# Local attention with the head slots on the partitions, and the heads turned by VectorE instead of TensorE

## Chip, core and metric

One Trainium2 chip, one core. The time is what the device takes for one execution of the program, in microseconds (us). The kernel before is given as the median of three runs.

## What is computed

The reference, cut to what matters: attention over chunks of 32 queries with 8 memory keys and a window of 56 keys, then two blocks of two matrix products each with a function between.

```python
# q, k, v: [4, 8, 768, 64]; mem_k, mem_v: [4, 8, 8, 64]
for c in range(nc):                                  # chunks of 32; 16 keys to the left, 8 to the right
    k_full = np.concatenate([mem_k, k_ctx], axis=2)
    scores = scale * np.matmul(q_c, k_full.transpose(0, 1, 3, 2))
    a = np.exp(scores - np.max(scores, axis=-1, keepdims=True))
    a = a / (np.sum(a, axis=-1, keepdims=True) + 1e-09)
    out[:, :, c_start:c_end] = np.matmul(a, v_full)
x = out.transpose(0, 2, 1, 3).reshape(B * S, H * D)  # 3072 x 512
h = x @ w_in;  x = np.maximum(0.01 * h, h) @ w_out   # first block, d_ff = 2048
h = x @ w_in2                                        # second block
P = a[0] + a[1]*h + a[2]*h**2 + a[3]*h**3
Q = 1.0 + abs(b[0])*abs(h) + abs(b[1])*h**2
out = (P / (Q + 1e-06)) @ w_out2
```

## The kernel before

**Tiles and phases.** The 3072 tokens are cut into 8 tiles of 384, each of 3 groups of 128 tokens (4 chunks of 32). Phase A computes the first block for each tile and, beside it, the attention of the next tile; phase B computes the second block. Every fp32 product of the blocks is three matmuls: high times high, low times high, high times low parts. In a tile, step f (16 of them, f counted from LAG = 3) is `gemm1` of f (12 matmuls of 384 columns, L412 to L414) and then `gemm2_a` of f - 3 (12 matmuls, L427 to L429). Two PSUM banks take the results of `gemm1` in turn.

**Attention inside the steps.** Group 0, 1, 2 of the next tile starts its scores at step 3, 7, 11. One step later come the transposes of the probabilities (L368), another later the values (L382), another later the turn of the heads (L392). TensorE does its part between `gemm1` and `gemm2_a` of that step. The waits for the next piece's inputs (`wait_scores`, which wants the heads of the group before saved in both parts, and `wait_values`) sit before the last three matmuls of `gemm1`. All of the loop's groups use the same two PSUM banks, 6 and 7.

- Scores: 32 matmuls of 64 rows by 32 columns, over pair of heads, head of the pair (par), chunk. The chunk chooses the output's strip of 32 partitions, par chooses the row half (64 of 128) and the bank. Eight heads lie as 4 pairs along the free axis.
- VectorE: maximum (L684), subtraction (L687), after ScalarE's exponential (L548) the sum (L694), the add of epsilon (L696) and the reciprocal (L699).
- Four TensorE transposes of the probabilities; ScalarE copies them to SBUF (L553); values, again 32 matmuls; VectorE multiplies by the reciprocal into SBUF (`normalise`, L705).
- `turn_heads`: four TensorE transposes (L392) give the heads with their features on the partitions, in PSUM. ScalarE copies them to the high part `x_hi` (L559), VectorE subtracts for the low part `x_lo` (L712), both after their own work for the step's product (L565, L571; L719, L722).

**The start.** The three groups of the first tile run before the loop with own banks and tiles (`first_att`), in orders written out by hand on each engine; TensorE fills the gaps with matmuls that nothing reads (`keep_warm`, L399). The first real matmul (L412) waits for the low part of the third group. GpSimd meanwhile splits each slice of the weights into high and low parts (L331, L334), for the first block until 80 us, for the second beside the last tile of phase A.

**Queues.** SP issues all DMAs: groups (L215, L221), weights (L232), intermediate results, in a fixed order with waits.

The step that the turn belongs to:

```python
gemm1(n0 + f, f % NF, ..., wait_for_next)
if f in SCORES_AT: scores(...)
if f in TRANSPOSE_AT: transpose_probs(...)
if f in VALUES_AT: values(...)
if f in TURN_AT: turn_heads(...)
gemm2_a(n0 + f - LAG, f - LAG, 0, t)
```

Of the kernel before, what the change touches and what calls it, by code (L numbers as in the profile page):

```python
# [25 lines left out]
F32 = mybir.dt.float32  # L26
F32R = mybir.dt.float32r
ALU = mybir.AluOpType
# [8 lines left out]
P = 128  # L37


PAIRS = HEADS // 2  # L40
CPG = P // CHUNK
TILE = 384
# [10 lines left out]
Q_W, K_W, V_W = PAIRS * P, PAIRS * CPG * KEYS, PAIRS * CPG * DH  # L53
# [12 lines left out]
TURN_AT = {f + 3: g for f, g in SCORES_AT.items()}  # L66


def build(nc, groups, weights, coef, ident_in, out):
# [16 lines left out]
    stats = sb("stats", [P, GPT, 4, HEADS], F32)  # L86
# [12 lines left out]
    probs_t = part(PAIRS * P)[0]  # L99
# [71 lines left out]
    def q_of(b, pair, par, c):  # L171
        at = pair * P + c * CHUNK
        return grp[b][DH * par:DH * (par + 1), at:at + CHUNK]

    def k_of(b, pair, par, c):
        at = Q_W + (pair * CPG + c) * KEYS
        return grp[b][DH * par:DH * (par + 1), at:at + KEYS]

    def v_of(b, pair, par, c):
        at = Q_W + K_W + (pair * CPG + c) * DH  # L180
        return grp[b][DH * par:DH * (par + 1), at:at + DH]

    class Att:


        def __init__(self, bank, probs, probs_t, st):
            self.bank, self.probs, self.probs_t = bank, probs, probs_t
            two = psum[:, bank:bank + 2, 0:PAIRS * KEYS]

            self.by_head = two.rearrange("p r (a k) -> p r a k", k=KEYS)  # L190
            self.turned = psum[:, bank, :].rearrange("p (a q) -> p a q", q=P)
            self.probs_v = probs.rearrange("p (a r k) -> p r a k", r=2, k=KEYS)
            self.probs_h = probs.rearrange("p (h k) -> p h k", k=KEYS)
            self.st = st
            self.max_v = st[:, 0, :].rearrange("p (a r) -> p r a", r=2)
            self.inv_v = st[:, 3, :].rearrange("p (a r) -> p r a", r=2)
# [9 lines left out]
    with nc.Block() as block:  # L206
# [139 lines left out]
        def _(pe):  # L346
# [8 lines left out]
            def scores(c, at):  # L355

                for pair in range(PAIRS):
                    for par in range(2):
                        for ch in range(CPG):
                            last = nc.tensor.matmul(  # L360
                                psum[CHUNK * ch:CHUNK * (ch + 1), at.bank + par, KEYS * pair:KEYS * (pair + 1)],
                                q_of(c % 2, pair, par, ch), k_of(c % 2, pair, par, ch), start=True, stop=True)
                last.then_inc(scores_ready, 1)

            def transpose_probs(g, at):
                pe.wait_ge(exp_ready, g + 1)
                for pair in range(PAIRS):
                    last = nc.tensor.transpose(psum[:, at.bank, P * pair:P * (pair + 1)],  # L368
                                               at.probs[:, P * pair:P * (pair + 1)], ident[:, :])
# [6 lines left out]
            def values(c, at):  # L376

                for pair in range(PAIRS):
                    for par in range(2):
                        for ch in range(CPG):  # L380
                            q0 = pair * P + ch * CHUNK
                            last = nc.tensor.matmul(  # L382
                                psum[CHUNK * ch:CHUNK * (ch + 1), at.bank + par, DH * pair:DH * (pair + 1)],
                                at.probs_t[DH * par:DH * (par + 1), q0:q0 + CHUNK],
                                v_of(c % 2, pair, par, ch), start=True, stop=True)
                last.then_inc(heads_ready, 1)

            def turn_heads(g, at):

                pe.wait_ge(normalised, g + 1)  # L390
                for pair in range(PAIRS):
                    last = nc.tensor.transpose(psum[:, at.bank, P * pair:P * (pair + 1)],  # L392
# [491 lines left out]
```

## Time and profile before

| what | value |
|---|---|
| median of three runs | 1173.3 us (1172.52 to 1176.18) |
| the profiled execution's own time | 1174.36 us |
| its span, first to last instruction | 1172.6 us |
| TensorE, matmuls busy | 1153.5 us, 98% of the span |
| TensorE, weight loads busy | 1080.6 us, 92% |
| VectorE busy | 724.7 us, 62% |
| ScalarE busy | 563.0 us, 48% |
| GpSimd busy | 130.0 us, 11% |
| granted clock of TensorE, mean | 0.999 of full speed |

The profile is of one execution. PE is TensorE's matmuls, PEld its weight loads, DVE VectorE, ACT ScalarE, POOL GpSimd, SP SyncE. L412 is line 412 of the kernel before. Matmuls are pipelined: the recorded duration of one is longer than the time from its start to the next one's, so TensorE's cost is read from start to start. The span is 1.8 us shorter than the time of the same execution.

### The profile page before, as it was taken

The numbers are of one execution on the slowest core, as the hardware profiler recorded it, in microseconds if no ns is written. First come the engines' busy times: TensorE is split into PE (matmuls) and PEld (weight loads), VectorE is DVE, ScalarE is ACT, GpSimd is POOL, SyncE is SP. The second block draws the span as 40 slices with busy tenths as digits, with TensorE's granted clock in tenths as the row PEclk, the third lists the DMA queues.
The fourth block names the chain that finished last, engine by engine and source line by source line (L and its number), as shares of the span: only waits on it lengthen the run. The fifth ranks groups of instructions, "written<-read, shape, count | busy, mean of one in ns | idle before, by whom it ended". The sixth has DMA issues, their size and how long they took to land.

```text
span 1172.6 us, 23562 instructions
## 1 busy us (share of the span) xinstructions
PE 1153.5 (98%) x9077; PEld 1080.6 (92%) x9077; DVE 724.7 (62%) x1363; ACT 563.0 (48%) x1154; POOL 130.0 (11%) x132
## 2 busy tenths in 40 slices
PE   8999999999999999999998999999999999999998
PEld 7999999999999999999997899999999899999996
DVE  4554434434334344433338888888887888888886
ACT  2323223232222232322225667676766767676765
POOL 5960000000000000000399000000000000000000
PEclk9999999999999999999999999999999999999999
DMA  7652212213122032200445102020200102020000
GB/s 284 206 162 80 66 46 101 73 40 109 61 100 69 23 127 64 82 19 2 175 131 154 44 1 82 1 81 1 82 1 31 52 0 81 0 81 1 28 1 28
DMA packets 24583, 81.19 MB, mean 69 GB/s; under 512 B 2848, under 2 KB 2976, under 8 KB 24480
## 3 DMA queue, kind: packets, MB, share of 16 engines
q1 hardware_dynamic: 24480, 79.77, 20.1%
q8 instruction: 70, 1.15, 0.4%
q14 instruction: 33, 0.27, 0.1%
HBM read 60.89 MB, written 18.87 MB: 68 GB/s over the span
## 4 chain that ended last, share of the span: by engine, by line
PE 94%; DVE 2%; issue 1%; DMA 1%; ACT 0%; POOL 0%; SPq 0%; DVEq 0%; ACTq 0%
PE psum L412 15%; PE psum L414 15%; PE psum L413 15%; PE psum L427 8%; PE psum L429 7%; PE psum L428 7%; PE psum L446 7%; PE psum L447 7%; PE psum L445 7%; PE psum L382 1%; PE psum L360 1%; PE psum L392 1%; PE psum L368 1%; PE psum L399 1%; DMA raw<-weights_in 1%
## 5 line engine op out<-in xcount | busy, mean ns | idle before, releaser
L412 PE MATMUL psum<-x_hi,w_hi 128*128 128x384 f32 x1024 | 343.7, 336 | 1.4 <-issue 1.4
L414 PE MATMUL psum<-x_hi,w_lo 128*128 128x384 f32 x1024 | 344.0, 336 | 0.0
L413 PE MATMUL psum<-x_lo,w_hi 128*128 128x384 f32 x1024 | 343.0, 335 | 0.0
L719 DVE TENSOR_TENSOR scratch<-psum,scratch 128x384 f32<-128x384 f32 x128 | 71.4, 558 | 273.2 <-ACT scratch L565 272.5
L565 ACT ACTIVATE scratch<-psum 128x384 f32<-128x384 f32 x128 | 63.0, 492 | 291.3 <-PE psum L414 290.3
L412 PEld LDWEIGHTS psum<-x_hi,w_hi 128*128 128x128 f32 x1024 | 192.3, 188 | 8.0 <-issue 2.2
L413 PEld LDWEIGHTS psum<-x_lo,w_hi 128*128 128x128 f32 x1024 | 192.2, 188 | 5.4
L414 PEld LDWEIGHTS psum<-x_hi,w_lo 128*128 128x128 f32 x1024 | 192.2, 188 | 0.0
L427 PE MATMUL psum<-g_hi,w_hi 128*128 128x384 f32 x512 | 179.4, 350 | 0.1
L428 PE MATMUL psum<-g_lo,w_hi 128*128 128x384 f32 x512 | 171.7, 335 | 0.0
L429 PE MATMUL psum<-g_hi,w_lo 128*128 128x384 f32 x512 | 171.6, 335 | 0.0
L445 PE MATMUL psum<-w_hi,g_hi 128*128 128x512 f32 x384 | 150.0, 391 | 8.6 <-DVE g_lo L728 7.4
L447 PE MATMUL psum<-w_hi,g_lo 128*128 128x512 f32 x384 | 151.9, 396 | 0.0
L446 PE MATMUL psum<-w_lo,g_hi 128*128 128x512 f32 x384 | 151.6, 395 | 0.0
L585 ACT ACTIVATE scratch<-psum,cf 128x384 f32<-128x384 f32 x128 | 74.6, 583 | 148.6 <-PE psum L414 147.2
L742 DVE SCALAR_TENSOR_TENSOR scratch<-scratch,cf 128x384 f32<-128x384 f32 x128 | 81.7, 638 | 76.6 <-ACT scratch L586 76.5
L722 DVE TENSOR_TENSOR g_lo<-scratch,g_hi 128x384 fp32r<-128x384 f32 x128 | 78.9, 616 | 74.7 <-ACT g_hi L571 74.7
L571 ACT CAST g_hi<-scratch 128x384 fp32r<-128x384 f32 x128 | 65.7, 513 | 81.0 <-DVE scratch L719 81.0
L331 POOL TENSOR_SCALAR w_hi<-raw 128x512 fp32r<-128x512 f32 x64 | 44.8, 700 | 509.9 <-DMA raw<-weights_in 509.9
L427 PEld LDWEIGHTS psum<-g_hi,w_hi 128*128 128x128 f32 x512 | 96.2, 188 | 4.0 <-issue 0.4
L428 PEld LDWEIGHTS psum<-g_lo,w_hi 128*128 128x128 f32 x512 | 96.3, 188 | 0.0
L429 PEld LDWEIGHTS psum<-g_hi,w_lo 128*128 128x128 f32 x512 | 96.1, 188 | 0.0
(59 smaller groups left out, 1442.5 us busy)
## 6 DMA issues: line engine op xcount, KB each, us to landing
scratch<-groups_in SPq DMA_DIRECT2D x24, 768.0 KB, 5.1
raw<-weights_in SPq DMA_DIRECT2D x64, 256.0 KB, 2.7
scratch<-groups_in SPq DMA_DIRECT2D x24, 512.0 KB, 4.0
x_hi_scratch<-x_hi SPq DMA_DIRECT2D x8, 768.0 KB, 3.7
x_lo_scratch<-x_lo SPq DMA_DIRECT2D x8, 768.0 KB, 5.6
x_hi<-x_hi_scratch SPq DMA_DIRECT2D x8, 768.0 KB, 4.4
x_lo<-x_lo_scratch SPq DMA_DIRECT2D x8, 768.0 KB, 5.9
out<-scratch SPq DMA_DIRECT2D x24, 256.0 KB, 2.2
```

Source lines behind the costliest of these rows:

```text
L412: nc.tensor.matmul(bank, hi, x_hi[:, b, k, :], start=(k == 0), stop=False)
L413: nc.tensor.matmul(bank, hi, x_lo[:, b, k, :], start=False, stop=False)
L414: last = nc.tensor.matmul(bank, lo, x_hi[:, b, k, :], start=False, stop=(k == KT - 1))
L427: nc.tensor.matmul(bank, hi, g_hi[:, f % G_RING, :], start=(f == 0), stop=False)
L428: nc.tensor.matmul(bank, hi, g_lo[:, f % G_RING, :], start=False, stop=False)
L429: last = nc.tensor.matmul(bank, lo, g_hi[:, f % G_RING, :], start=False, stop=(f == NF - 1))
L445: nc.tensor.matmul(bank, hi, w_hi[:, f, 1, :], start=(f == 0), stop=False)
L446: nc.tensor.matmul(bank, hi, w_lo[:, f, 1, :], start=False, stop=False)
L447: last = nc.tensor.matmul(bank, lo, w_hi[:, f, 1, :], start=False, stop=(f == NF - 1))
L585: nc.scalar.activation(absb, h, ACT.Abs, scale=cf[:, 4:5])
L722: nc.vector.tensor_tensor(g_lo[:, f % G_RING, :], leaky[f % 2], g_hi[:, f % G_RING, :].bitcast(F32), ALU.subtract).then_inc(g_lo_ready, 1)
L742: nc.vector.scalar_tensor_tensor(quad[c], h2, cf[:, 6:7], absb, ALU.mult, ALU.add).then_inc(quad_ready, 1)
```

## The change

Heads are numbered as 2 sets of 4 slots. The slot chooses the strip of 32 partitions, and the chunks now lie along the free axis. In scores the row half is (slot + set) mod 2 and the bank is the set. In the values the row half is the chunk's parity and so is the bank, and each matmul writes its 64 columns as two runs of 32. After the multiplication VectorE's transpose of 32x32 blocks puts the heads into SBUF, in `probs_t`, with the features on the partitions, in another order than before; the rows of the first weight matrix are put into that order on the host. ScalarE's copy and VectorE's subtraction read the heads from SBUF. TensorE's `turn_heads` is gone. At the start there are 4 and 14 warming matmuls where 2, 4 and 8 stood between the turns, and VectorE saves the low part of group 1 before it multiplies group 2. The diff, cut to its core:

```diff
 
-PAIRS = HEADS // 2
+SETS, SLOTS = 2, 4
 CPG = P // CHUNK
+DHALVES = DH // CHUNK
...
-TURN_AT = {f + 3: g for f, g in SCORES_AT.items()}
+SAVE_AT = {f + 3: g for f, g in SCORES_AT.items()}
...
-    stats = sb("stats", [P, GPT, 4, HEADS], F32)
+    stats = sb("stats", [P, GPT, 5, HEADS], F32)
...
-    def q_of(b, pair, par, c):
-        at = pair * P + c * CHUNK
-        return grp[b][DH * par:DH * (par + 1), at:at + CHUNK]
-
-    def k_of(b, pair, par, c):
-        at = Q_W + (pair * CPG + c) * KEYS
-        return grp[b][DH * par:DH * (par + 1), at:at + KEYS]
-
-    def v_of(b, pair, par, c):
...
+
+    def half_of(st, j):
+        return (j + st) % 2
+
+    def q_of(b, st, j, c):
+        at = (2 * st + j // 2) * P + c * CHUNK
+        r0 = DH * half_of(st, j)
+        return grp[b][r0:r0 + DH, at:at + CHUNK]
+
+    def k_of(b, st, j, c):
+        at = Q_W + ((2 * st + j // 2) * CPG + c) * KEYS
+        r0 = DH * half_of(st, j)
+        return grp[b][r0:r0 + DH, at:at + KEYS]
+
+    def v_of(b, st, j, cp, c2):
+        at = Q_W + K_W + ((st * 2 + cp) * SLOTS + j) * DH
+        return grp[b][DH * c2:DH * (c2 + 1), at:at + DH]
...
-            two = psum[:, bank:bank + 2, 0:PAIRS * KEYS]
-
-            self.by_head = two.rearrange("p r (a k) -> p r a k", k=KEYS)
-            self.turned = psum[:, bank, :].rearrange("p (a q) -> p a q", q=P)
-            self.probs_v = probs.rearrange("p (a r k) -> p r a k", r=2, k=KEYS)
-            self.probs_h = probs.rearrange("p (h k) -> p h k", k=KEYS)
-            self.st = st
-            self.max_v = st[:, 0, :].rearrange("p (a r) -> p r a", r=2)
-            self.inv_v = st[:, 3, :].rearrange("p (a r) -> p r a", r=2)
...
+            self.heads_t = probs_t
+
+            self.scores = psum[:, bank:bank + 2, 0:CPG * KEYS].rearrange("p s (c k) -> p s c k", k=KEYS)
+
+            self.values = psum[:, bank:bank + 2, 0:2 * SETS * DH].rearrange("p e (x r) -> p e x r", r=CHUNK)
+            self.values_at = psum[:, bank:bank + 2, 0:2 * SETS * DH].rearrange(
+                "p e (s h c r) -> p e s h c r", s=SETS, h=DHALVES, r=CHUNK)
+            self.probs_s = probs.rearrange("p (s c k) -> p s c k", s=SETS, k=KEYS)
+            self.probs_k = probs.rearrange("p (a e k) -> p a e k", e=2, k=KEYS)
+            self.heads = probs.rearrange("p (e x r) -> p e x r", e=2, r=CHUNK)
+            self.heads_tv = probs_t.rearrange("p (e k n) -> p e k n", e=2, k=KT)
+            self.max_v = st[:, 0, :].rearrange("p (s c) -> p s c", s=SETS)
+            self.sums = st[:, 1, :]
+            self.sums_v = st[:, 1, :].rearrange("p (e a) -> p a e", e=2)
+            self.safe = st[:, 2, :]
+            self.safe_v = st[:, 2, :].rearrange("p (b c) -> p b c", c=2)
+
+            self.inv = st[:, 3:5, :].rearrange("p a n -> p (a n)")
+            self.inv_v = self.inv.rearrange("p (b h c) -> p b h c", h=DHALVES, c=2)
+            self.inv_b = self.inv.rearrange("p (e x) -> p e x", e=2)
...
             def scores(c, at):
 
-                for pair in range(PAIRS):
-                    for par in range(2):
-                        for ch in range(CPG):
+                for cc in range(CPG):
+                    col = (cc % 2) * 2 + cc // 2
+                    for st in range(SETS):
+                        for j in range(SLOTS):
                             last = nc.tensor.matmul(
-                                psum[CHUNK * ch:CHUNK * (ch + 1), at.bank + par, KEYS * pair:KEYS * (pair + 1)],
-                                q_of(c % 2, pair, par, ch), k_of(c % 2, pair, par, ch), start=True, stop=True)
+                                psum[CHUNK * j:CHUNK * (j + 1), at.bank + st, KEYS * col:KEYS * (col + 1)],
+                                q_of(c % 2, st, j, cc), k_of(c % 2, st, j, cc), start=True, stop=True)
                 last.then_inc(scores_ready, 1)
...
                 pe.wait_ge(exp_ready, g + 1)
-                for pair in range(PAIRS):
-                    last = nc.tensor.transpose(psum[:, at.bank, P * pair:P * (pair + 1)],
-                                               at.probs[:, P * pair:P * (pair + 1)], ident[:, :])
+                for a in range(2 * SETS):
+                    last = nc.tensor.transpose(psum[:, at.bank, P * a:P * (a + 1)],
+                                               at.probs[:, P * a:P * (a + 1)], ident[:, :])
                 last.then_inc(transposed, 1)
...
             def values(c, at):
 
-                for pair in range(PAIRS):
-                    for par in range(2):
-                        for ch in range(CPG):
-                            q0 = pair * P + ch * CHUNK
-                            last = nc.tensor.matmul(
-                                psum[CHUNK * ch:CHUNK * (ch + 1), at.bank + par, DH * pair:DH * (pair + 1)],
-                                at.probs_t[DH * par:DH * (par + 1), q0:q0 + CHUNK],
-                                v_of(c % 2, pair, par, ch), start=True, stop=True)
+                for st in range(SETS):
+                    for cp in range(2):
+                        for c2 in range(2):
+                            for j in range(SLOTS):
+                                q0 = (st * 2 + cp) * P + j * CHUNK
+                                last = nc.tensor.matmul(
+                                    at.values_at[CHUNK * j:CHUNK * (j + 1), c2, st, :, cp, :],
+                                    at.probs_t[DH * c2:DH * (c2 + 1), q0:q0 + CHUNK],
+                                    v_of(c % 2, st, j, cp, c2), start=True, stop=True)
                 last.then_inc(heads_ready, 1)
-
-            def turn_heads(g, at):
-
-                pe.wait_ge(normalised, g + 1)
-                for pair in range(PAIRS):
-                    last = nc.tensor.transpose(psum[:, at.bank, P * pair:P * (pair + 1)],
-                                               at.probs[:, P * pair:P * (pair + 1)], ident[:, :])
-                last.then_inc(turned, 1)
...
                             transpose_probs(g0 + TRANSPOSE_AT[f], loop_att[TRANSPOSE_AT[f]])
                         if f in VALUES_AT:
                             values(c0 + VALUES_AT[f], loop_att[VALUES_AT[f]])
-                        if f in TURN_AT:
-                            turn_heads(g0 + TURN_AT[f], loop_att[TURN_AT[f]])
                     gemm2_a(n0 + f - LAG, f - LAG, 0, t)
...
             first_scores(2)
             keep_warm(2)
             first_values(1)
-            turn_heads(0, first_att[0])
-            keep_warm(2)
+            keep_warm(4)
             first_values(2)
-            turn_heads(1, first_att[1])
-            keep_warm(4)
-            turn_heads(2, first_att[2])
-            keep_warm(8)
+            keep_warm(14)
             pe.wait_ge(x_ready, GPT)
...
                 act.wait_ge(turned, g + 1)
                 if t is not None and gi == 0:
                     act.wait_ge(y_stored, 32 * t + 1)
-                nc.scalar.copy(x_hi[:, b, :, P * gi:P * (gi + 1)], at.turned).then_inc(xh_ready, 1)
+                to = x_hi[:, b, :, P * gi:P * (gi + 1)].rearrange("p k (e n) -> p e k n", e=2)
+                nc.scalar.copy(to, at.heads_tv).then_inc(xh_ready, 1)
...
                 edge = None
                 if tp == 0 and gi == 0:
-                    edge = at.by_head[0:CHUNK, :, :, N_MEM:N_MEM + LEFT]
+                    edge = at.scores[:, :, 0, N_MEM:N_MEM + LEFT]
                 if tp == 1 and gi == GPT - 1:
-                    edge = at.by_head[P - CHUNK:P, :, :, KEYS - RIGHT:KEYS]
+                    edge = at.scores[:, :, CPG - 1, KEYS - RIGHT:KEYS]
                 if edge is not None:
...
-                nc.vector.tensor_reduce(at.max_v, at.by_head, AX.X, ALU.max).then_inc(maxima_ready, 1)
+                nc.vector.tensor_reduce(at.max_v, at.scores, AX.X, ALU.max).then_inc(maxima_ready, 1)
 
                 dve.wait_ge(maxima_ready, g + 1)
-                nc.vector.tensor_tensor(at.probs_v, at.by_head,
-                                        at.max_v.unsqueeze(3).broadcast_to([P, 2, PAIRS, KEYS]),
+                nc.vector.tensor_tensor(at.probs_s, at.scores,
+                                        at.max_v.unsqueeze(3).broadcast_to([P, SETS, CPG, KEYS]),
                                         ALU.subtract).then_inc(shifted, 1)
 
             def sum_rows(g, at):
 
                 dve.wait_ge(exp_ready, g + 1)
-                nc.vector.tensor_reduce(at.st[:, 1, :], at.probs_h, AX.X, ALU.add).then_inc(sums_ready, 1)
+                nc.vector.tensor_reduce(at.sums_v, at.probs_k, AX.X, ALU.add).then_inc(sums_ready, 1)
                 dve.wait_ge(sums_ready, 3 * g + 1)
-                nc.vector.tensor_scalar(at.st[:, 2, :], at.st[:, 1, :], SUM_EPS, None, ALU.add
+                nc.vector.tensor_scalar(at.safe, at.sums, SUM_EPS, None, ALU.add
                                         ).then_inc(sums_ready, 1)
                 dve.wait_ge(sums_ready, 3 * g + 2)
-                nc.vector.reciprocal(at.st[:, 3, :], at.st[:, 2, :]).then_inc(sums_ready, 1)
+                nc.vector.reciprocal(at.inv_v, at.safe_v.unsqueeze(2).broadcast_to([P, 4, DHALVES, 2])
+                                     ).then_inc(sums_ready, 1)
 
             def normalise(g, at):
 
                 dve.wait_ge(heads_ready, g + 1)
                 dve.wait_ge(sums_ready, 3 * g + 3)
-                nc.vector.tensor_tensor(at.probs_v, at.by_head,
-                                        at.inv_v.unsqueeze(3).broadcast_to([P, 2, PAIRS, DH]),
+                nc.vector.tensor_tensor(at.heads, at.values,
+                                        at.inv_b.unsqueeze(3).broadcast_to([P, 2, 8, CHUNK]),
                                         ALU.mult).then_inc(normalised, 1)
+
+            def turn_heads(g, at):
+
+                dve.wait_ge(normalised, g + 1)
+                nc.vector.transpose(at.heads_t, at.probs).then_inc(turned, 1)
 
             def save_heads_low(g, gi, b, at):
                 dve.wait_ge(xh_ready, g + 1)
-                cols = slice(P * gi, P * (gi + 1))
-                nc.vector.tensor_tensor(x_lo[:, b, :, cols], at.turned, x_hi[:, b, :, cols].bitcast(F32),
-                                        ALU.subtract).then_inc(x_ready, 1)
+                to = x_lo[:, b, :, P * gi:P * (gi + 1)].rearrange("p k (e n) -> p e k n", e=2)
+                hi = x_hi[:, b, :, P * gi:P * (gi + 1)].rearrange("p k (e n) -> p e k n", e=2)
+                nc.vector.tensor_tensor(to, at.heads_tv, hi.bitcast(F32), ALU.subtract).then_inc(x_ready, 1)
...
                             sum_rows(g0 + TRANSPOSE_AT[f], loop_att[TRANSPOSE_AT[f]])
                         if f in VALUES_AT:
                             normalise(g0 + VALUES_AT[f], loop_att[VALUES_AT[f]])
-                        if f in TURN_AT:
-                            save_heads_low(g0 + TURN_AT[f], TURN_AT[f], (tp + 1) % 2, loop_att[TURN_AT[f]])
+                            turn_heads(g0 + VALUES_AT[f], loop_att[VALUES_AT[f]])
+                        if f in SAVE_AT:
+                            save_heads_low(g0 + SAVE_AT[f], SAVE_AT[f], (tp + 1) % 2, loop_att[SAVE_AT[f]])
...
             sum_rows(0, first_att[0])
             sum_rows(1, first_att[1])
             normalise(0, first_att[0])
+            turn_heads(0, first_att[0])
             shift_scores(2, 2, 0, 0, first_att[2])
             normalise(1, first_att[1])
+            turn_heads(1, first_att[1])
             save_heads_low(0, 0, 0, first_att[0])
             sum_rows(2, first_att[2])
+            save_heads_low(1, 1, 0, first_att[1])
             normalise(2, first_att[2])
-            save_heads_low(1, 1, 0, first_att[1])
+            turn_heads(2, first_att[2])
             save_heads_low(2, 2, 0, first_att[2])
...
+    slots = np.array([[SLOTS * (p // 2) + 2 * (p % 2) + (r + p // 2) % 2 for r in range(2)] for p in range(HEADS // 2)])
+    qg = q.reshape(BATCH, HEADS, n_groups, P, DH)[:, slots].transpose(0, 3, 2, 5, 1, 4)
+    kg = windows(k, mem_k)[:, slots].transpose(0, 3, 2, 6, 1, 4, 5)
+    vg = windows(v, mem_v).reshape(BATCH, SETS, SLOTS, n_groups, 2, 2, KEYS, DH).transpose(0, 3, 4, 6, 1, 5, 2, 7)
...
-    weights = np.concatenate([slices(inputs["moe_w_in"], inputs["moe_w_out"]),
+    w_in = inputs["moe_w_in"].reshape(SETS, SLOTS, DHALVES, CHUNK, D_FF).transpose(0, 2, 1, 3, 4).reshape(D_MODEL, D_FF)
+    weights = np.concatenate([slices(w_in, inputs["moe_w_out"]),
                               slices(inputs["moe2_w_in"], inputs["moe2_w_out"])])
```

## Rows read from the trace of the kernel before

**Rows 1.** The page: busy time and share by engine; granted clock; the chain by engine.
```profile
PE 1153.5 (98%) x9077; PEld 1080.6 (92%) x9077; DVE 724.7 (62%) x1363; ACT 563.0 (48%) x1154; POOL 130.0 (11%) x132
...
PEclk9999999999999999999999999999999999999999
...
PE 94%; DVE 2%; issue 1%; DMA 1%; ACT 0%; POOL 0%; SPq 0%; DVEq 0%; ACTq 0%
```

**Rows 2.** Groups by shape: count, busy us, mean ns, idle before; small matmuls of TensorE.
```profile
L360 PE MATMUL psum<-scratch 64*32 64x64 f32 x1536 | 20.6, 224 | 1.2 <-DMA scratch<-groups_in 1.2
L382 PE MATMUL psum<-scratch 64*32 64x64 f32 x1472 | 19.7, 224 | 0.7 <-DMA scratch<-groups_in 0.4 <-ACT scratch L553 0.3
...
L392 PE MATMUL psum<-ident,scratch 128*128 128x128 f32 x88 | 13.2, 273 | 0.0
```

**Rows 3.** Timeline of TensorE, 47 to 50 us: start, duration, instruction; one turn.
```profile
47.65 0.33 PE L412 MATMUL psum<-x_hi,w_hi 128*128 128x384 f32 x1
...
48.51 0.34 PE L414 MATMUL psum<-x_hi,w_lo 128*128 128x384 f32 x1
48.69 0.60 PE L392 MATMUL psum<-ident,scratch 128*128 128x128 f32 x4
...
49.66 0.34 PE L427 MATMUL psum<-g_hi,w_hi 128*128 128x384 f32 x1
```

**Rows 4.** Timeline of TensorE's weight loads at 33.8 us: one block of scores.
```profile
33.78 0.70 PEld L360 LDWEIGHTS psum<-scratch 64*32 64x32 f32 x64 [0.25 <-issue]
```

**Rows 5.** Timeline, 121 to 129 us: one group's multiplication, copy, low part, last gemm1 matmuls.
```profile
121.81 0.68 DVE L705 TENSOR_TENSOR scratch<-psum,stats 128x512 f32<-128x512 f32 x1
...
126.36 0.58 ACT L559 CAST x_hi<-psum 128x512 fp32r<-128x512 f32 x1
...
126.97 0.69 DVE L712 TENSOR_TENSOR x_lo<-psum,x_hi 128x512 fp32r<-128x512 f32 x1
...
128.73 0.33 PE L412 MATMUL psum<-x_hi,w_hi 128*128 128x384 f32 x1
```

**Rows 6.** Lines L722 and L696 in a stretch: ns min/median/max; busy us.
```profile
L722 DVE TENSOR_TENSOR g_lo<-scratch,g_hi x12: 558/946/1636, 29.3 to 74.7; 128x384 fp32r<-128x384 f32 x12
...
28.00:80.00 52.00, 11.77 (x12) 1.00 0.61 202
...
L722 DVE TENSOR_TENSOR g_lo<-scratch,g_hi x101: 557/559/561, 85.1 to 557.3; 128x384 fp32r<-128x384 f32 x101
...
L696 DVE TENSOR_SCALAR stats<-stats x2: 545/896/1247, 42.3 to 62.3; 128x8 f32<-128x8 f32 x2
```

**Rows 7.** Timeline, 19 to 26 us: the end of the start, as far as named.
```profile
19.04 0.69 DVE L705 TENSOR_TENSOR first<-psum,stats 128x512 f32<-128x512 f32 x1 [2.38 <-PE psum L382]
...
20.80 0.68 DVE L694 TENSOR_REDUCE stats<-first 128x8 f32<-128x512 f32 x1
...
21.25 0.86 PE L382 MATMUL psum<-scratch 64*32 64x64 f32 x64 [0.39 <-DMA scratch<-groups_in]
...
21.51 0.18 DVE L696 TENSOR_SCALAR stats<-stats 128x8 f32<-128x8 f32 x1
21.72 0.20 DVE L699 RECIPROCAL stats<-stats 128x8 f32<-128x8 f32 x1
...
22.14 0.69 DVE L705 TENSOR_TENSOR first<-psum,stats 128x512 f32<-128x512 f32 x1 [0.22 <-PE psum L382]
...
23.59 1.64 PE L399 MATMUL psum<-g_hi 128*128 128x384 f32 x8
...
23.87 0.59 ACT L559 CAST x_hi<-psum 128x512 fp32r<-128x512 f32 x1 [0.56 <-PE psum L392]
24.49 0.69 DVE L712 TENSOR_TENSOR x_lo<-psum,x_hi 128x512 fp32r<-128x512 f32 x1 [0.45 <-ACT x_hi L559]
...
25.23 0.44 PE L412 MATMUL psum<-x_hi,w_hi 128*128 128x384 f32 x1
```

**Rows 8.** Waits: who waited for whom, us in all, times, longest us.
```profile
PE psum L445 <- DVE g_lo L728: 7.4, 6, 2.2
```

More of the change, by code:

```diff
@@ L52 @@
 STEPS_A = TILES * NF
-Q_W, K_W, V_W = PAIRS * P, PAIRS * CPG * KEYS, PAIRS * CPG * DH
+Q_W, K_W, V_W = HEADS * P // 2, HEADS * CPG * KEYS // 2, HEADS * CPG * DH // 2
 GRP_W = Q_W + K_W + V_W
@@ L98, in build @@
     probs = part(HEADS * KEYS)[0]
-    probs_t = part(PAIRS * P)[0]
+    probs_t = part(HEADS * P // 2)[0]
     scaled = part(TILE)[0]
@@ L169, in build @@
     o_saved = S("o_saved")
-    def q_of(b, pair, par, c):
-        at = pair * P + c * CHUNK
-        return grp[b][DH * par:DH * (par + 1), at:at + CHUNK]
-    def k_of(b, pair, par, c):
-        at = Q_W + (pair * CPG + c) * KEYS
-        return grp[b][DH * par:DH * (par + 1), at:at + KEYS]
-    def v_of(b, pair, par, c):
-        at = Q_W + K_W + (pair * CPG + c) * DH
-        return grp[b][DH * par:DH * (par + 1), at:at + DH]
+    def half_of(st, j):
[11 more added lines that the diff above has]
+        return grp[b][DH * c2:DH * (c2 + 1), at:at + DH]
     class Att:
@@ L628, in tile_a @@
                             save_probs_t(g0 + TRANSPOSE_AT[f], loop_att[TRANSPOSE_AT[f]])
-                        if f in TURN_AT:
-                            save_heads(g0 + TURN_AT[f], TURN_AT[f], (tp + 1) % 2, loop_att[TURN_AT[f]], t)
+                        if f in SAVE_AT:
+                            save_heads(g0 + SAVE_AT[f], SAVE_AT[f], (tp + 1) % 2, loop_att[SAVE_AT[f]], t)
                 save_y_high(t, tp)
@@ L794, in tile_a @@
                             normalise(g0 + VALUES_AT[f], loop_att[VALUES_AT[f]])
-                        if f in TURN_AT:
-                            save_heads_low(g0 + TURN_AT[f], TURN_AT[f], (tp + 1) % 2, loop_att[TURN_AT[f]])
+                            turn_heads(g0 + VALUES_AT[f], loop_att[VALUES_AT[f]])
+                        if f in SAVE_AT:
+                            save_heads_low(g0 + SAVE_AT[f], SAVE_AT[f], (tp + 1) % 2, loop_att[SAVE_AT[f]])
                 save_y_low(t, tp)
@@ L859, in windows @@
         full = np.concatenate([m, ctx], axis=3)
-        return full.reshape(BATCH, PAIRS, 2, n_groups, CPG, KEYS, DH)
-    qg = q.reshape(BATCH, PAIRS, 2, n_groups, P, DH).transpose(0, 3, 2, 5, 1, 4)
-    kg = windows(k, mem_k).transpose(0, 3, 2, 6, 1, 4, 5)
-    vg = windows(v, mem_v).transpose(0, 3, 2, 5, 1, 4, 6)
+        return full.reshape(BATCH, HEADS, n_groups, CPG, KEYS, DH)
+    slots = np.array([[SLOTS * (p // 2) + 2 * (p % 2) + (r + p // 2) % 2 for r in range(2)] for p in range(HEADS // 2)])
+    qg = q.reshape(BATCH, HEADS, n_groups, P, DH)[:, slots].transpose(0, 3, 2, 5, 1, 4)
+    kg = windows(k, mem_k)[:, slots].transpose(0, 3, 2, 6, 1, 4, 5)
+    vg = windows(v, mem_v).reshape(BATCH, SETS, SLOTS, n_groups, 2, 2, KEYS, DH).transpose(0, 3, 4, 6, 1, 5, 2, 7)
     groups = np.concatenate([a.reshape(GROUPS, P, -1) for a in (qg, kg, vg)], axis=2)
```

## The prediction

> **What bounds the kernel now.** I read the page's busy shares first, then its chain, then the groups by shape, then the timeline stretch by stretch. The page has TensorE busy 98% of the span, and puts 94% of the chain that ended last on it, at a granted clock in the top tenth all through; VectorE is busy 62% [rows 1]. So what TensorE doesn't have to do comes off the time, and what VectorE is given costs nothing unless TensorE comes to wait for it. The places where it can are the start, where nothing else is ready, and the wait for the saved heads before each group's scores. A tie within 0.3% (3.5 us) is what I call no change. The profiled execution took 1174.36 us around a span of 1172.6, 1.06 us above the median 1173.3; I sum against it and take the same difference off the median.
>
> **What goes from TensorE.** In the loops 21 groups of 128 tokens turn their heads with four transposes each, 84 in all; the 88 of the row hold four of the start's as well [rows 2]. What they cost is read from start to start. In the plain stretch five large matmuls take 0.86 us (47.65 to 48.51), 0.172 each. From the last one before the transposes (48.51) to the fourth behind (49.66) there are 1.15 us, where four plain steps would be 0.69. The rest, 0.46 us, is the price of one group: transposes, and the slower spacing just after them [rows 3]. 21 x 0.46 = **9.7 us** comes off, and since TensorE never waits there, all of it. The three groups before the loop are told below.
>
> **Small matmuls, reordered.** Scores stay 32 matmuls of 64 rows by 32 columns (64 records), values too. Before, four in a row use one half of the rows while the output strip moves; now the scores' row half alternates with the strip. Both orders visit the eight pairs of half and strip once in each eight matmuls. Values keep their order, but write two runs of 32 columns instead of one of 64. Scores and values now take the same time, 224 ns each and 64 in the same block, though they read quite different operands [rows 2], which is what a rate set by this rotation would give. I take 0. The ends: an eighth less of the 0.70 us block [rows 4], one of the eight positions, 0.09 us a group, so -1.8 us; and both halves in turn where they now overlap, so that the block is there twice, 21 x 0.70 = +14.7 us. The second is a rival. The strided output has no row; a slower write of it is counted with that rival. The Trainium skill, "PSUM — Partial Sum Buffer", Specifications (TRN2), says that a non-contiguous pattern in PSUM slows matmuls significantly; by that the values' block would grow, and no row here shows such a pattern being written by a matmul.
>
> **What VectorE gets.** One 128x512 transpose per group, SBUF to SBUF. No row has one. The nearest is VectorE's pass over the same 512 columns, the multiplication just ahead of it, 0.68 us [rows 5], and I take that; the ends are 0.5 and twice it, 1.4. In the loop it is covered: the multiplication ends at 122.5, ScalarE copies the heads at 126.36 behind its own step's work, so up to 3.8 us of transpose cost nothing. VectorE's low part ends at 127.66; the scores' wait sits before the last three gemm1 matmuls, at 128.73 [rows 5], or 128.27 without the turn. There is 0.6 us of room left, so what is late next in the loop is nothing. ScalarE's copy and the reciprocal with 16 results in place of 8 stay under the same cover, and the edge mask is the same number of instructions.
>
> **The subtraction of the low part.** It read PSUM and SBUF and now reads SBUF twice. A VectorE subtraction of this kind takes 559 ns when GpSimd is idle, but 946 in the median and up to 1636 while GpSimd splits the first weights (until 80 us) [rows 6]; the twelve of that stretch sum to 11.77 us, which makes 0.98 each, +0.42, and at most +1.08. The add of epsilon shows it too: 545 and 1247 ns in the stretch, where it took 0.18 us at 21.51 [rows 6, 7]. [...] In the first tile of the loop a hold of up to 1.08 us can outlast the 0.6 us of room before the next scores, for the two groups that others follow: I put +0.2 us.
>
> **The start.** Now TensorE's first real matmul goes at 25.23, behind multiplication (2), TensorE's transposes, ScalarE's copy and VectorE's low part (2), in turn [rows 7]. The new VectorE queue from the end of multiplication (1) at 19.73: turn (1) 0.70 with its gap; low (0) 0.69 + 0.42 + 0.03 = 1.14; sum, epsilon and reciprocal of (2) 1.13 as now (20.80 to 21.92), plus 0.42 for the epsilon add held by GpSimd; low (1) 1.14; multiplication (2) 0.71, which stood at 22.14 and now starts at 24.3; turn (2) 0.69; ScalarE's copy with both handovers 0.70; low (2) 1.11 and 0.05 to TensorE. The sum is 7.79, so 27.5, **+2.3 us** against 25.23 [rows 7]. Everything behind is TensorE's own work and moves with it. Ends: without any hold by GpSimd 25.8 (+0.6); with the four at their longest (1.08) and both turns doubled, 31.5 (+6.3). Values (2) end at 22.1; the 14 warming matmuls behind them, at the 0.19 us of the eight at 23.59 (1.64 less the last one's tail, over seven), fill until 24.7 [rows 7], so TensorE then idles 2.8 us; the longest wait that VectorE causes it now is 2.2 us, with the granted clock still at its upper level, 2.4 GHz [rows 1, 8]. If it fell for a few microseconds, that would add one or two.
>
> **Sum.** -9.7 + 0 + 0.2 + 2.3 = -7.2 us: 1167.2 for a profiled execution like the one shown, **1166.1** as the median.
>
> **Rivals.** *TensorE takes the two row halves in turn when they write one bank.* Before, row half and bank went together (bank + par); now each set of four scores alternates halves within a bank. If they can't write together, scores lose their overlap: +14.7 us, so 1166.1 + 14.7 = 1180.8, slower. It decides against the change from 7.2 / 21 = 0.34 us more per group on, and a slower values' write would count there too. For it: no row of before has the pattern. Against: in the old order too, different strips write a bank at the same time, and nothing suggests that the bank is what they share. The Trainium skill, "TensorEngine Tiling (Array Packing)", Gotcha 1, says just this, that different row tiles cannot access the same PSUM bank simultaneously; no run so far shows it. I give it 7%.
> *The start grows more.* All four held instructions at their longest, or a doubled transpose, or a clock that falls in the wait: 1.4 to 4 us more, 1167.5 to 1170.1. For it: the spread in rows 6; against: it needs several at once. 13%, half of it inside no change.
> *The transposes were hidden.* If TensorE's time for them is filled by something else, only the additions stay: 1173.3 + 2.5 = 1175.8, no change. Against it the spacing of rows 3. 4%.
> The forecast's own case has 76%.
>
> **How the numbers follow.** The time is that of the likeliest case. Its bounds: below, the start without holds (-1.7) and most of what the scores can give (-1.5): 1162.9; above, +1.7 for the start and for slower half switches, and the second rival's part: 1170.0. That leaves out the first and third rivals and the worst starts. Faster by over 0.3% is below 1169.8: the forecast's case and half of the second rival, and little more: 0.84. Slower is the first rival with a rest for things unseen, 0.07. The same is what is left, 0.09.
>
> **What would show it.** In the profile after: no transposes behind the multiplication on TensorE, four fewer per group; the spacing of rows 3 unbroken; the scores' block still 0.70 us for 64 records, 1.4 if the first rival holds; a VectorE transpose of 0.6 to 0.8 us, and no TensorE wait for the low part in the loop after 80 us; low parts of 0.7 to 1.8 us before 80 and 0.69 after; the first gemm1 matmul near 27.5; the second half of the kernel unchanged in length. Wrong would be a first matmul before 25.2, a scores' block that changed by over 0.1, or TensorE waiting each group.

## The result, and the profile after

The changed kernel takes 1169.62 us, the median of 20 runs (1166.43 to 1174.19), against 1173.33 us of 20 runs of the kernel before (1171.92 to 1177.7). The ratio is 0.9967, interval 0.9955 to 0.9978: 3.9 us faster (2.6 to 5.3), where 7.2 us were forecast. It lies just inside the stated range. The profiled execution took 1169.97 us around a span of 1168.2 us.

The page of the changed kernel, answering to [rows 1]:

```profile
PE 1145.4 (98%) x8985; PEld 1073.1 (92%) x8985; DVE 743.9 (64%) x1387; ACT 564.8 (48%) x1154; POOL 134.0 (11%) x132
...
PEclk9999999999999999999999999999999999999999
...
PE 95%; DVE 2%; issue 1%; DMA 1%; ACT 0%; DVEq 0%; ACTq 0%
```

TensorE has less to do by 8 us (1153.5 before), the span is shorter by only 4.4. Its groups by shape, answering to [rows 2]; `L379` is scores, `L402` values, `L720` the new transpose, `L726` the low part, `L706` the reciprocal:

```profile
L379 PE MATMUL psum<-scratch 64*32 64x64 f32 x1536 | 20.6, 224 | 1.9 <-DMA scratch<-groups_in 1.9
L402 PE MATMUL psum<-scratch 64*32 64x64 f32 x1472 | 19.9, 225 | 3.1 <-DMA scratch<-groups_in 2.8 <-ACT scratch L559 0.2
L726 DVE TENSOR_TENSOR x_lo<-scratch,x_hi 128x512 fp32r<-128x512 f32 x23 | 17.1, 741 | 0.7 <-ACT x_hi L566 0.7
...
L720 DVE STREAM_TRANSPOSE scratch<-scratch 128x512 f32<-128x512 f32 x22 | 15.6, 711 | 0.8
...
L706 DVE RECIPROCAL stats<-stats 128x16 f32<-128x16 f32 x24 | 6.1, 253 | 0.8
```

Scores and values keep their 224 to 225 ns with 64 records in the same block, the line of TensorE's turn is gone, and one VectorE transpose takes 711 ns.

Where the time came from is read first from the chain of waits: the starts of the scores of two groups that follow each other in one tile (start, us, instruction). Kernel before, then the changed one:

```profile
109.85 0.79 PE psum L360 x53
...
129.41 0.79 PE psum L360 x53
```

```profile
110.50 0.79 PE psum L379 x53
...
129.58 0.79 PE psum L379 x53
```

19.56 us became 19.08, so 0.48 to 0.49 us per group and some 10.2 us for 21 groups. Then the first matmul of the second phase, as the line's records give it (ns min/median/max, first and last start), before and after:

```profile
L445 PE MATMUL psum<-w_hi,g_hi x384: 387/389/505, 631.6 to 1167.6; 128*128 128x512 f32 x192
```

```profile
L457 PE MATMUL psum<-w_hi,g_hi x384: 387/389/632, 623.4 to 1163.5; 128*128 128x512 f32 x192
```

Phase B begins 8.2 us earlier (631.6, 623.4), but its last such matmul comes only 4.1 us earlier (1167.6, 1163.5). Taken matmul by matmul, the lead over the kernel before falls in two places: by 1.2 us near 640 and by 2.9 us near 906. The first real matmul went from 25.23 to 27.70. So phase A behaves as forecast to a microsecond (+2.5 at the start, -10.6 behind it), and **4.1 us are lost again in phase B, whose code was not touched**.

The start in the changed kernel, VectorE and TensorE only (`L411` warming matmuls, `L726` low parts, `L703` the add of epsilon):

```profile
19.24 0.76 PE L411 MATMUL psum<-g_hi 128*128 128x384 f32 x3
...
19.55 0.88 DVE L726 TENSOR_TENSOR x_lo<-scratch,x_hi 128x512 fp32r<-128x512 f32 x1
...
21.06 0.52 DVE L703 TENSOR_SCALAR stats<-stats 128x8 f32<-128x8 f32 x1
...
21.79 0.89 DVE L726 TENSOR_TENSOR x_lo<-first,x_hi 128x512 fp32r<-128x512 f32 x1
...
22.85 1.01 PE L402 MATMUL psum<-scratch 64*32 64x64 f32 x64 [2.84 <-DMA scratch<-groups_in]
...
23.79 4.08 PE L411 MATMUL psum<-g_hi 128*128 128x384 f32 x14
...
26.02 0.88 DVE L726 TENSOR_TENSOR x_lo<-scratch,x_hi 128x512 fp32r<-128x512 f32 x1 [0.69 <-ACT x_hi L566]
...
27.70 0.34 PE L424 MATMUL psum<-x_hi,w_hi 128*128 128x384 f32 x1
```

TensorE has nothing from 20.0 to 22.85, because the values of the third group land late in this execution. The 14 warming matmuls behind take 4.08 us, so the first real matmul waits for them: the last low part had ended at 26.90. The stretches (length, busy time by engine, then the granted clock as a share of full speed, the transfers' share and GB/s) say why, here and in the first steps of phase B:

```profile
24.00:27.50 3.50, 3.50 (x13) 3.50 (x14) 2.17 (x3) 0.62 (x1) 3.33 (x4) 0.60 1.01 404
...
612.00:638.00 26.00, 20.12 (x105) 17.98 (x104) 23.61 (x31) 15.96 (x32) 25.09 (x23) 1.00 0.49 157
638.00:642.00 4.00, 4.00 (x13) 3.26 (x13) 4.00 (x8) 2.03 (x4) 1.44 (x1) 0.60 0.88 352
```

The granted clock was 0.60 in the first and the third of these, a mean over a part at each of its two levels, 1.2 and 2.4 GHz. The kernel before had 1.00 in the same step of phase B with TensorE busy as little, 19.6 of 26 us:

```profile
620.00:646.00 26.00, 19.62 (x103) 17.53 (x102) 23.60 (x30) 15.98 (x32) 24.53 (x22) 1.00 0.53 170
```

Last, VectorE just behind the second phase's loop jump, and the stretches around it with the transfers' share and GB/s at the end:

```profile
903.50 0.61 DVE L767 SCALAR_TENSOR_TENSOR scratch<-scratch,cf,psum 128x384 f32<-128x384 f32 x1
907.60 0.56 DVE L771 SCALAR_TENSOR_TENSOR scratch<-scratch 128x384 f32<-128x384 f32 x1 [3.49 <-issue]
```

```profile
902.00:904.00 2.00, 1.28 (x7) 0.98 (x6) 1.97 (x4) 1.33 (x4) 0.00 (x0) 1.00 0.98 381
904.00:906.00 2.00, 2.00 (x9) 1.31 (x7) 0.11 (x1) 0.71 (x2) 0.00 (x0) 1.00 0.81 339
906.00:908.00 2.00, 0.05 (x1) 0.00 (x0) 0.40 (x1) 0.00 (x0) 0.00 (x0) 1.00 0.04 9
```

VectorE stands for 3.49 us between two instructions for neither of which the profile shows a wait (`issue`), and TensorE has 0.05 us of work in 2. Nothing in [rows 8] answers to this. At the same jump the kernel before has as many transfers and no such pause; its TensorE waits 0.71 us:

```profile
910.00:912.00 2.00, 1.29 (x6) 1.11 (x7) 2.00 (x6) 1.65 (x4) 0.00 (x0) 1.00 1.01 415
```

### The profile page after: what moved, and what is told of

Same layout as the page of the kernel before. It is cut to its first block, busy times and chain, and to the rows that moved or that the text cites. A ratio compares the mean times of both kernels' runs of the same rounds, so it can differ in the third digit from the quotient of the medians.

```text
span 1168.2 us, 23402 instructions
## 1 busy us (share of the span) xinstructions
PE 1145.4 (98%) x8985; PEld 1073.1 (92%) x8985; DVE 743.9 (64%) x1387; ACT 564.8 (48%) x1154; POOL 134.0 (11%) x132
## 4 chain that ended last, share of the span: by engine, by line
PE 95%; DVE 2%; issue 1%; DMA 1%; ACT 0%; DVEq 0%; ACTq 0%
PE psum L424 15%; PE psum L426 15%; PE psum L425 15%; PE psum L439 8%; PE psum L441 7%; PE psum L440 7%; PE psum L458 7%; PE psum L459 7%; PE psum L457 7%; PE psum L379 2%; PE psum L402 2%; DMA scratch<-groups_in 1%; PE psum L411 1%; PE psum L387 1%; DVE scratch L761 1%
## 5 line engine op out<-in xcount | busy, mean ns | idle before, releaser
L349 POOL TENSOR_SCALAR w_hi<-raw 128x512 fp32r<-128x512 f32 x64 | 48.4, 757 | 499.8 <-DMA raw<-weights_in 499.8
```

## The experiments

Theories for the missing 3.3 us: *A*, chance, which either kernel meets; *B*, the new start brings half-clock stretches; *place*, VectorE's pause depends on where its code lies. All times are compared with the kernel before on the same chip; its median was 1174.3, 1173.3 and 1175.1 us in the three sets.

### The two kernels again (`before_again`, `after_again`)

No edit.

> The kernel before once more, unchanged, for a second profile and the granted clock of each run. Theory A (the change does in phase A what was forecast, and its gain is lost again to stretches at half clock and to one late code fetch of VectorE, which come by chance to either kernel): this kernel too shows runs with a mean clock below 0.998, and they are slower by about 1.7 us for each 0.0015 of clock; its first real matmul varies by some 1.5 us with the landing of the third group's values. Theory B (the new start brings them): clocks of 0.999 and over in nearly all its runs, first real matmul near 25.2 again.

> The changed kernel once more, unchanged. Theory A: the loop's part is the same to 0.1 us (scores to scores 19.08 us in place of 19.56), the half-clock stretches are at other places or missing. Theory B: again TensorE idles near 20 to 23 us, a half-clock stretch follows right behind it, and the first real matmul is near 27.7. If VectorE's 3.5 us pause at 904 us is set by the place of its code, it comes again; if it is chance, not.

Before: 1173.4 us, ratio 1.0 (0.9985 to 1.0014), first real matmul at 24.4, no pause. Changed: 1170.83 us, ratio 0.9964 (0.9948 to 0.998), scores to scores 19.09 us, first real matmul at 27.55, and VectorE's pause again at the same instruction, 3.2 us. The granted clock, as a mean over an execution, averages 0.9965 over the changed kernel's ten runs and 0.9986 over the other's ten. So the pause belongs to the changed kernel, and theory A falls for it. For the clock it falls in part only. The lower level comes more often in the changed kernel, but the kernel before meets it too: one of its ten runs had a mean of 0.997 and took 1177.5 us, and 19 more on the same chip averaged 0.9982. The changed kernel's runs spread with the clock, from 1164.9 us at 1.000 to 1172.2 at 0.995. The start of `after_again`:

```profile
19.22 1.69 DVE L726 TENSOR_TENSOR x_lo<-scratch,x_hi 128x512 fp32r<-128x512 f32 x1
...
21.47 2.70 PE L411 MATMUL psum<-g_hi 128*128 128x384 f32 x14
...
21.54 1.24 DVE L703 TENSOR_SCALAR stats<-stats 128x8 f32<-128x8 f32 x1
...
25.91 1.58 DVE L726 TENSOR_TENSOR x_lo<-scratch,x_hi 128x512 fp32r<-128x512 f32 x1 [0.68 <-ACT x_hi L566]
...
27.55 0.69 PE L424 MATMUL psum<-x_hi,w_hi 128*128 128x384 f32 x1 [3.38 <-DVE x_lo L726]
```

```profile
27.50:31.00 3.50, 3.45 (x11) 3.45 (x12) 0.00 (x0) 0.00 (x0) 3.22 (x4) 0.51 0.99 394
```

Here the values came in time, and the queue told in the prediction is bare: the low parts are held by GpSimd (1.69 and 1.58 us in place of 0.69), the add of epsilon too (1.24), TensorE waits 3.4 us and starts its real work at 0.51 of the clock. The stretch at 638 us is missing here; another stands right behind the pause:

```profile
908.00:912.00 4.00, 3.46 (x12) 3.46 (x13) 4.00 (x9) 2.02 (x4) 0.00 (x0) 0.57 0.01 2
```

With it the pause costs 4.0 us of the lead over the kernel before, where it cost 2.9 in the first profile.

### The turn alone (`no_turn`)

```diff
-                                        ALU.mult).then_inc(normalised, 1)
+                                        ALU.mult).then_inc(turned, 1)
...
-                        if f in TURN_AT:
-                            turn_heads(g0 + TURN_AT[f], loop_att[TURN_AT[f]])
```

> The kernel before without the four TensorE transposes that turn the heads, and nothing in their place, so its heads go on unturned. If they are on the path, scores to scores falls by 0.46 to 0.48 us per group and phase A's 21 groups by 9.7 to 10.1 us; the start falls by up to 1 us, so the time is 10 to 11 us below before: what the change could bring at most by this part. If they were hidden, under 3 us.

1163.79 us, ratio 0.9913 (0.9886 to 0.994): 10.2 us, first real matmul at 23.54, phase B unchanged. Its scores, from the chain:

```profile
126.18 0.79 PE psum L360 x53
...
145.33 0.79 PE psum L360 x53
```

19.15 us, 0.41 per group or 8.6 us for 21; most of the rest is the start. The transposes were on the path. The remaining 0.08 per group comes from elsewhere.

### The transpose twice (`twice_turned`)

```diff
                 dve.wait_ge(normalised, g + 1)
+                if twice:
+                    nc.vector.transpose(at.heads_t, at.probs).then_inc(turned_once, 1)
+                    dve.wait_ge(turned_once, g - 2)
                 nc.vector.transpose(at.heads_t, at.probs).then_inc(turned, 1)
```

> The changed kernel with VectorE's transpose issued twice per group in the loop. If the 0.71 us is covered, nothing moves: the same time within 0.3 percent and scores to scores 19.08 us. If VectorE is late for the next scores, each of 14 groups that another follows in its tile pays up to 0.7 us, 10 us in all.

Its extra transposes and its scores:

```profile
L722 DVE STREAM_TRANSPOSE scratch<-scratch 128x512 f32<-128x512 f32 x21 | 15.0, 712 | 0.7
```

```profile
110.22 0.79 PE psum L380 x53
...
129.30 0.79 PE psum L380 x53
```

The second transpose costs nothing in the loop: 19.08 us still. But the kernel was faster than the changed one with one transpose, 1165.19 us, ratio 0.9932 (0.9907 to 0.9958), where the same time was expected, and had no pause in phase B. That was the hint that the place of VectorE's code matters.

### Row half equal to the set (`half_is_set`)

```diff
     def half_of(st, j):
-        return (j + st) % 2
+        return st
```

> The changed kernel with the scores' row half equal to the set (four matmuls in a row on one half, one half per bank), the host's packing of q and k changed with it. Without its turn the kernel before takes 19.15 us from scores to scores, the changed one 19.07. If the alternation of halves gives these 0.08 us, this run shows 19.15; if they come from elsewhere (the values' shape, VectorE's and ScalarE's part), it stays 19.07. If a bank shared by both halves cost anything, it would be below 19.07. The time moves by under 2 us, VectorE's pause at 904 us stays.

1169.87 us, ratio 0.9969 (0.9952 to 0.9987). From the chain:

```profile
110.93 0.79 PE psum L379 x53
...
130.00 0.79 PE psum L379 x53
```

19.07 us: the alternation neither gives nor costs anything, and a bank that both halves write costs nothing either.

### TensorE kept busy at the start (`fill_wait`)

```diff
-            first_values(2)
-            keep_warm(14)
+            first_values(2, warm=11)
+            keep_warm(24)
```

> The changed kernel with 8 more warming matmuls ahead of values (2) and 10 more behind them. Theory C (the start leaves TensorE idle for 2 to 3 us twice, and a stretch of 3.4 us at half clock follows, which costs up to 1.7 us): no half-clock stretch before 40 us, the first real matmul at 27 to 28 as before, scores to scores of the first two groups as later, median 1 to 2 us lower. If the stretches have nothing to do with the idle, they stay and the median too.

TensorE in the timeline, and one stretch:

```profile
22.78 0.86 PE L402 MATMUL psum<-scratch 64*32 64x64 f32 x64 [1.80 <-DMA scratch<-groups_in]
23.57 4.43 PE L411 MATMUL psum<-g_hi 128*128 128x384 f32 x24
27.84 0.33 PE L424 MATMUL psum<-x_hi,w_hi 128*128 128x384 f32 x1
```

```profile
24.00:28.00 4.00, 4.00 (x25) 4.00 (x24) 1.80 (x3) 0.62 (x1) 3.83 (x5) 1.00 1.01 366
```

The values came as late as in the changed kernel's profile (22.78), but now the clock stays at 1.00, and 24 warming matmuls take hardly more than 14 did. 1168.22 us, ratio 0.9954 (0.994 to 0.9969), mean clock over the runs 0.998. That is 1.4 to 2.6 us under the two medians of the changed kernel; the intervals overlap, so the clock at the start is shown by the profile, and its price in time is not shown apart from the noise.

### VectorE's order at the start (`both_start`)

```diff
-            save_heads_low(0, 0, 0, first_att[0])
             sum_rows(2, first_att[2])
-            save_heads_low(1, 1, 0, first_att[1])
+            save_heads_low(0, 0, 0, first_att[0])
             normalise(2, first_att[2])
             turn_heads(2, first_att[2])
+            save_heads_low(1, 1, 0, first_att[1])
```

Ahead of values (2) it has the 11 warming matmuls of `fill_wait` too.

> The changed kernel with 8 more warming matmuls ahead of values (2), and on VectorE the sum of group 2 ahead of the low part of 0, and the low part of 1 behind the turn of 2. Queue theory (VectorE's order sets the first real matmul): it goes near 25.5 in place of 27.6, and the median falls by 2 us and by what the clock gives, 2 to 4 us in all. If the landing of the third group's values sets it, it stays above 27.

First real matmul at 26.51, 1 us and not 2 earlier: low (0) was held for a whole microsecond (1.68 us), the two at the end for 0.4 each. 1168.23 us, ratio 0.9949 (0.9932 to 0.9967), no faster than `fill_wait`. Both theories were half right. The profiled execution was the slowest of its five, 1172.56 us: behind VectorE's pause TensorE ran at the lower level for almost 7 us.

```profile
908.00:915.00 7.00, 6.52 (x19) 6.00 (x20) 5.75 (x12) 4.30 (x9) 0.00 (x0) 0.52 0.00 0
```

### VectorE's code moved (`shift16`, `before_shift12`)

```diff
             dve.sem_inc(yl_saved, KT)
+            for _ in range(16):
+                dve.sem_inc(spare, 1)
```

> The changed kernel with 16 semaphore increments that nobody waits for at the head of VectorE's program, so that all its later code lies 16 instructions further on. If the 3.2 to 3.5 us pause of VectorE at 904 us is set by where its code lies, it is gone or at another instruction, and the median is about 2.9 us lower, as it was with the transpose issued twice; if the pause is of the change itself, it stays.

> The kernel before with 12 semaphore increments that nobody waits for at the head of VectorE's program: by the instructions recorded, the changed kernel's VectorE code for the second phase lies 12 further on than in the kernel before (3 at the start, 6 in the loop, 3 in the tail). Place theory: the pause of 3.2 to 3.5 us just behind the second phase's loop jump, which the kernel before never showed, appears here too, and the median is 2 to 3 us above the kernel before. If the pause belongs to something else in the change (its waits, its timing against the transfers), this run equals the kernel before.

`shift16` took 1165.74 us, ratio 0.9934 (0.9911 to 0.9956), 3.9 to 5.1 us under the changed kernel's medians where 2.9 were expected. The same two instructions in it, with no pause:

```profile
903.62 0.61 DVE L768 SCALAR_TENSOR_TENSOR scratch<-scratch,cf,psum 128x384 f32<-128x384 f32 x1
904.15 0.55 DVE L772 SCALAR_TENSOR_TENSOR scratch<-scratch 128x384 f32<-128x384 f32 x1
```

The start is as bad as before in it (first real matmul at 27.48 behind 3.48 us of waiting, clock 0.53 from 27.5 to 31), and still its runs average a granted clock of 0.9978.

And the kernel before, its VectorE code moved by 12 as the change moves it:

```profile
910.38 0.61 DVE L755 SCALAR_TENSOR_TENSOR scratch<-scratch,cf,psum 128x384 f32<-128x384 f32 x1
914.59 0.56 DVE L759 SCALAR_TENSOR_TENSOR scratch<-scratch 128x384 f32<-128x384 f32 x1 [3.61 <-issue]
```

The pause of 3.61 us is there, at the same place, and the clock falls behind it:

```profile
916.00:920.00 4.00, 4.00 (x15) 3.86 (x15) 3.73 (x8) 2.52 (x6) 0.00 (x0) 0.57 0.00 0
```

1178.33 us, ratio 1.0032 (1.0014 to 1.005), slower by 3.8 us, where 2 to 3 were expected. Until then this execution had run as the kernel before does: first real matmul at 25.26, phase B's first at 631.5. Its eight runs average a clock of 0.9971, the kernel before beside them 0.9985, though its start is the old one. So the place of VectorE's code alone brings the pause to one kernel and takes it from the other, and part of what the clock costs comes with it. That it is the fetch of code that comes late behind the loop jump is the plainest reading, and argued only. The transfers alone don't make it: they were at 339 to 381 GB/s at the pause, but at 415 in the kernel before, which has none.

### Together (`fill_shift`, `combined`)

The edits of `fill_wait` and `shift16`; and VectorE's order of `both_start` with 11 and 20 warming matmuls and the 16 increments.

> The changed kernel with the warming matmuls of fill_wait and the 16 increments of shift16. If the two losses are separate they add up: no pause at 904 us, no half-clock stretch before 40 us, the median 2.9 us under fill_wait's, near 1165, ratio near 0.993.

> The changed kernel with VectorE's order of both_start, 8 more warming matmuls ahead of values (2) and 6 more behind, and the 16 increments. First real matmul 1 us before that of the changed kernel, near 26.5, no pause at 904 us, no half-clock stretch before 40 us: the median near 1164, ratio 0.992, faster than both kernels. That is the change's forecast (7.2 us) with a little more, if the two losses were what was missing.

`fill_shift`: 1164.0 us of four runs, ratio 0.9905 (0.989 to 0.9921), better than expected. `combined`: 1166.38 us of five, ratio 0.9928 (0.9914 to 0.9942), first real matmul at 25.97, near its forecast ratio, 2.4 us above its forecast time. Neither shows the pause or a clock under 1.00 before 40 us. Both beat both kernels; which of the two is the better stays open, since their intervals overlap and the profiled executions stand the other way round (1167.72 and 1166.11 us).

## Why the forecast was right, and where it was short

- **The turn on TensorE** was sized at 0.46 us per group, 9.7 in all. Taken out alone it gave 0.41 (8.6 for 21 groups), with all of the change 0.49 (10.2). Right in kind and within 0.05 per group; that the whole came out above 9.7 and not below is luck.
- **The reordered small matmuls** at 0: right by `half_is_set` and by the 224 ns. The first rival, the row halves in turn, falls; so does a slower strided write, at least for runs of 32 columns. The 0.08 us that the change gives beside the turn stays open: in `no_turn` the large matmuls just behind a block of small ones are 0.18 us apart for a few, in the changed kernel 0.174, and no run says why. Such small steps come without a change on TensorE too: in `before_shift12` the distance is 19.61 us, in the kernel before 19.56.
- **VectorE's transpose** at 0.68 us (measured 0.71) and covered in the loop: right, by `twice_turned` with room for a second.
- **The low part held by GpSimd**: right in kind. In the first tile of the loop one distance from scores to scores was 19.46 us in the profile of the changed kernel in place of 19.07, and up to 20.25 in `both_start`; the 0.2 us put there was too little by up to 1 us.
- **The start** at 27.5: measured 27.70, 27.55, 27.48. In the first of these the late transfer and warming matmuls at the fallen clock made it, in the second the queue as told, with longer holds. Right in size, by luck in the first; and for the clock the prediction had named the idle (2.8 us) and its price ("one or two") but left it out of the sum. That is the first step that failed: TensorE does fall to its lower level there, in the changed kernel's profiles each time, and `fill_wait` gets it back. It is about half of the clock that the change loses: the runs average 0.9965 for the changed kernel, 0.998 with the start filled, 0.9978 with the pause gone (`shift16`), 0.999 with both (`fill_shift`).
- **Phase B unchanged in length** was the step that failed most. Its code was the same, but VectorE's pause cost 2.9 us there (TensorE's lead over the kernel before falls from 7.0 to 4.1 us across it), and 4.0 us in `after_again`, where the clock fell behind it. It fell so in three of the six profiles with the pause (`after_again`, `both_start`, `before_shift12`). This is a price that no row of before could show, because the kernel before hasn't got the pause until its code is moved.
- A half-clock stretch at 638 us took 1.2 us more in the profile. It stood in the changed kernel's first profile but not in `after_again`, in six of its variants and in `before_shift12`, not in the two profiles of the kernel before, nor in `no_turn` and `twice_turned`. TensorE is busy only about three quarters of that part in every kernel; what decides it is open, and no run was made for it. In `before_shift12` it cost nothing: where TensorE of the kernel before waits 2.19 us for VectorE, up to 646 us, it waits 0.66 us there.

Put together: -7.2 forecast, -0.7 by the larger gain in the loop, +2.9 by the pause, and 1 to 2 by the clock at the start and in phase B (an estimate: the part of it is not measured by itself), gives -3 to -4; measured -3.9. The second rival (a start that grows more) had the clock in it and told part of the truth; with the pause removed and TensorE kept busy the change gives more than was forecast.

## What to carry to other kernels

- What the bounding engine no longer does comes off the time in full where nothing else is late. Look then at the places where that engine was only just kept busy, and fill a new idle of the size seen here (2.7 to 3.5 us) with matmuls that nothing reads.
- When an engine's program grows or shrinks, profile the untouched phases too: a pause of microseconds behind a loop jump can come or go with the place of the code. Moving the code by some instructions that do nothing tells it from a real cost in one run.
- Before work is moved from PSUM operands to SBUF operands on VectorE, look whether GpSimd works at that time.

## What the runs showed of the hardware that was not expected

VectorE stood for 3.2 to 3.6 us behind a loop jump in all six profiles of the five kernels whose VectorE code lay at one place (the changed kernel, `half_is_set`, `fill_wait`, `both_start`, `before_shift12`), and in none of the six kernels where it lay elsewhere. Row halves of 64 that write different strips of one PSUM bank at once cost nothing measurable (19.07 us with and without). An add over 8 columns on VectorE, which reads one tile in SBUF only, took 0.18 us in one place and 1.24 us in another while GpSimd worked; so in these runs it isn't only instructions with two SBUF inputs that are held. And at the start, after 2.7 to 3.5 us without a matmul, TensorE ran at a mean granted clock of 0.51 to 0.60 over 3.5 us, in all five profiles that had such an idle there (the changed kernel's two, `half_is_set`, `shift16`, `twice_turned`). The 2.4 to 2.8 us that VectorE's pause left it without a matmul brought a fall in three profiles of six, so the length of the idle alone doesn't tell.
